# Gate logits of a fused attention and mixture-of-experts kernel: gate weights as the stationary operand, in column quarters

## What was changed

The gate is widened to 32 columns (8 of weights, the others set to zero once) and becomes the stationary operand; a chunk of `xT` is the moving one, 128 columns. Chunk c of a step writes the 32 PSUM partitions from 32c on, in the 128 columns that belong to the step's batch and half, so that the logits stand with experts on partitions. After the last step VectorE copies the 96x512 block to `lgT`, TensorE transposes it in four parts to token rows in bank `BA`, and the bias addition reads them there. One of the seven warm-up matmuls that follow is left out.

```diff
-        wg = sb("wg", [P, KC, E])
+        wg = sb("wg", [P, KC, 32])
+        lgT = sb("lgT", [NCH * 32, 4, P])
...
-            sp.dma_start(wg[:, :, :], w_gate.rearrange("(c p) e -> p c e", p=P)).then_inc(s_sml, 16)
+            sp.wait_ge(s_wgz, 1)
+            sp.dma_start(wg[:, :, 0:E], w_gate.rearrange("(c p) e -> p c e", p=P)).then_inc(s_sml, 16)
...
+            pool.memset(wg[:, :, :], 0.0).then_inc(s_wgz, 1)
...
             dve.wait_ge(s_lg, NH)
-            link(dve.tensor_tensor(lg[:, :, :], ps[:, BL, 0:NT * E].rearrange("p (t e) -> p t e", e=E),
+            dve.tensor_copy(lgT[:, :, :], ps[0:96, BL, :].rearrange("p (q i) -> p q i", i=P)).then_inc(s_lt, 1)
+            dve.wait_ge(s_ltt, 1)
+            link(dve.tensor_tensor(lg[:, :, :], ps[:, BA, 0:NT * 32].rearrange("p (t e) -> p t e", e=32)[:, :, 0:E],
                                    btok[:, :, :], ALU.add))
...
             def logits(n):
                 b, pair, half = step_of(n)
-                t0 = b * (NT // B) + half * NCH
+                cols = slice((2 * b + half) * P, (2 * b + half + 1) * P)
                 pe.wait_ge(s_xe, n + 1)
...
                 for c in range(NCH):
-                    ins = pe.matmul(ps[:, BL, (t0 + c) * E:(t0 + c + 1) * E], xT[:, n % 2, c * P:(c + 1) * P],
-                                    wg[:, pair, :], start=(n == 0 and c == 0), stop=True, skip_group_check=True)
+                    ins = pe.matmul(ps[32 * c:32 * c + 32, BL, cols], wg[:, pair, :], xT[:, n % 2, c * P:(c + 1) * P],
+                                    start=(n == 0), stop=True, skip_group_check=True)
                 ins.then_inc(s_lg, 1)
+
+            def logit_transposes():
+                pe.wait_ge(s_lt, 1)
+                for q in range(4):
+                    ins = pe.transpose(ps[:, BA, q * 96:(q + 1) * 96], lgT[:, q, :], ident[0:96, 0:96])
+                ins.then_inc(s_ltt, 1)
...
-            keep_warm(7, BO)
+            logit_transposes()
+            keep_warm(6, BO)
```

More of the change, by code:

```diff
@@ L198, in build @@
         s_lg = sem("s_lg")
+        s_wgz = sem("s_wgz")
+        s_lt = sem("s_lt")
+        s_ltt = sem("s_ltt")
         s_r = sem("s_r")
```

## The program it belongs to

```python
x = np.ascontiguousarray(attn_out.transpose(0, 2, 1, 3)).reshape(B * S, H * D)
# the gate: x is 1536x512, w_gate 512x8
logits = x @ w_gate + modality_bias[modality_id]
e_idx = np.argmax(logits, axis=1)
probs = np.exp(logits - logits.max(-1, keepdims=True))
probs /= probs.sum(-1, keepdims=True) + 1e-09
gate_w = probs[np.arange(N), e_idx]
for e in range(E):
    h = np.maximum(x[e_idx == e] @ w1[e], 0.0)
    out[e_idx == e] = gate_w[e_idx == e, None] * (h @ w2[e])
# then the second network on all tokens
h = x @ w_in
out = (h * np.clip(h + 3.0, 0.0, 6.0) / 6.0) @ w_out
```

## The kernel as it stood

| | before |
|---|---|
| median of 3 runs | 515.99 us (515.92 to 516.91) |
| profiled execution, its own time | 516.2 us |
| profiled execution, span | 514.3 us |
| mean granted TensorE clock | 0.975 |
| TensorE matmul busy | 491.5 us (96%) |
| weight loads busy | 423.0 us (82%) |
| VectorE busy | 247.4 us (48%) |
| ScalarE busy | 204.6 us (40%) |
| TensorE on the chain that ended last | 87% |
| DMA on that chain | 4% |

### Its profile

One profiled execution on the slowest core, in us unless ns is written; L12 is line 12 of the kernel. 1 busy time (PEld: TensorE's weight loads), 2 busy tenths in 40 slices (PEclk: granted clock), 3 DMA queues, 4 the chain that ended last, 5 costly groups with the idle time before them and its releaser, 6 DMA issues.

```text
span 514.3 us, 7905 instructions
## 1 busy us (share of the span) xinstructions
PE 491.5 (96%) x2931; PEld 423.0 (82%) x2935; DVE 247.4 (48%) x430; ACT 204.6 (40%) x318; POOL 47.7 (9%) x51
## 2 busy tenths in 40 slices
PE   5899995899999999999999999999999999999995
PEld 2788882689999999999888888888888888888884
DVE  2665667466543543534543554454554344454332
ACT  1344430475442524333444443344443344443331
POOL 5122213610000000000000000300000030000003
PEclk9699997799999999999999999999999999999999
DMA  5898721993324242424322233332233242220002
GB/s 165 186 362 276 242 65 47 318 371 119 143 82 164 82 160 84 141 104 137 109 82 83 82 110 130 121 132 83 82 106 133 89 159 87 83 82 1 0 1 83
DMA packets 48624, 65.38 MB, mean 127 GB/s; under 512 B 4944, under 2 KB 32592, under 8 KB 48592
## 3 DMA queue, kind: packets, MB, share of 16 engines
q1 hardware_dynamic: 39984, 55.09, 32.5%
q0 software_dynamic: 1920, 6.29, 3.4%
q10 hardware_dynamic: 6688, 3.56, 2.3%
HBM read 58.12 MB, written 6.29 MB: 125 GB/s over the span
## 4 chain that ended last, share of the span: by engine, by line
PE 87%; DMA 4%; SPq 3%; DVE 3%; POOL 1%; issue 1%; ACT 0%; POOLq 0%; DVEq 0%; ACTq 0%
PE ps L974 13%; PE ps L972 13%; PE ps L973 13%; PE ps L940 13%; PE ps L942 13%; PE ps L941 13%; PE ps L871 2%; PE ps L828 2%; PE ps L859 2%; SPq L263 1%; PE ps L855 1%; DMA w_raw<-in_moe_w 1%; PE ps L839 1%; DMA kv_in<-in_kv 1%; PE ps L879 1%
## 5 line engine op out<-in xcount | busy, mean ns | idle before, releaser
L713 DVE TENSOR_TENSOR w_lo<-w_raw,w_hi 128x1024 fp32r<-128x1024 f32 x80 | 94.7, 1222 | 66.8 <-ACT w_hi L454 66.7
L940 PE MATMUL ps<-x_hi,w_hi 128*128 128x512 f32 (+2 forms) x320 | 120.0, 375 | 1.5 <-DVE x_lo L727 1.0
L942 PE MATMUL ps<-x_hi,w_lo 128*128 128x512 f32 (+2 forms) x320 | 119.4, 373 | 0.0
L941 PE MATMUL ps<-x_lo,w_hi 128*128 128x512 f32 (+2 forms) x320 | 119.3, 373 | 0.0
L454 ACT ACTIVATE w_hi<-w_raw 128x1024 fp32r<-128x1024 f32 x80 | 80.6, 1052 | 55.6 <-PE ps L974 50.9
L784 DVE SCALAR_TENSOR_TENSOR gated<-relu,ps 128x512 f32<-128x512 f32 x48 | 33.0, 687 | 101.2 <-ACT relu L518 100.3
L518 ACT ACTIVATE relu<-ps,half 128x512 f32<-128x512 f32 x48 | 33.0, 687 | 117.7 <-PE ps L942 117.7
L972 PE MATMUL ps<-w_hi,h_hi 128*128 128x512 f32 x192 | 75.6, 394 | 0.0
L974 PE MATMUL ps<-w_hi,h_lo 128*128 128x512 f32 x192 | 75.4, 393 | 0.0
L973 PE MATMUL ps<-w_lo,h_hi 128*128 128x512 f32 x192 | 74.9, 390 | 0.0
L940 PEld LDWEIGHTS ps<-x_hi,w_hi 128*128 128x128 f32 x320 | 60.1, 188 | 10.2 <-issue 1.4
(11 more groups left out here) (127 smaller groups left out, 486.1 us busy)
## 6 DMA issues: line engine op xcount, KB each, us to landing
w_raw<-in_moe_w SPq DMA_DIRECT2D x32, 512.0 KB, 4.4
w_raw<-in_moe_w_in SPq DMA_DIRECT2D x24, 512.0 KB, 3.3
w_raw<-in_moe_w_out SPq DMA_DIRECT2D x24, 512.0 KB, 5.0
qk_in<-in_qk SPq DMA_DIRECT2D x16, 384.0 KB, 5.2
kv_in<-in_kv SPq DMA_DIRECT2D x16, 384.0 KB, 5.1
x_scratch<-xo ACTq DMA_DIRECT2D x16, 192.0 KB, 3.8
mask<-powers SPq DMA_DIRECT2D x8, 64.0 KB, 5.0
cst<-in_cst ACTq DMA_DIRECT2D x1, 404.0 KB, 5.3
```

What stands on the lines that cost most here:

```text
L713: dve.tensor_tensor(w_lo[:, p % 2, part, :], w_raw[:, p % 4, part, :], w_hi[:, p % 2, part, :].bitcast(F32), ALU.subtract).then_inc(s_wlo, 1)
L940: pe.matmul(bank_out, sh_, mh_, start=(z == 0), stop=False)
L941: pe.matmul(bank_out, sh_, ml_, start=False, stop=False)
L942: ins = pe.matmul(bank_out, sl_, mh_, start=False, stop=(z == len(pairs) - 1))
```

## On the chip

Faster: a run takes 0.56% less time than it did.

| | before | after |
|---|---|---|
| median | 516.08 us | 513.95 us |
| ratio after to before, 95% interval | | 0.9944 (0.9922 to 0.9965) |
| profiled execution, span | 514.3 us | 510.8 us |
| mean granted TensorE clock | 0.975 | 0.977 |
| TensorE matmul busy | 491.5 us | 484.4 us |

The ratio is 0.56% less time, or 2.9 us (1.8 to 4.0). Ratios are taken over all the fast runs of both kernels, so they need not be the quotient of the two medians, which lie 2.1 us apart. The forecast was made from 515.99 us; the ratio puts the kernel after at 513.1 us beside that, near the upper end of the range, and the plain median is 0.35 us above it. The gain is a little over half of the forecast 5.2 us.

A forecast was written before the change was run, and what follows sets the result against it. TensorE was taken to bound the kernel where the change acts. Logits -7.0 us, work after the last logits +1.5 and loads arriving late +0.3 gave -5.2 us, so 510.8 us, between 508.4 and 513.6.

The forecast's parts named there:

- The price of the new logits: In each attention step on TensorE, six narrow logits records at 0.055 us each take 0.33 us, 0.44 less.
- the lower price: If three column quarters overlap better than two halves, a step's logits save 8.8 us in all, at perhaps 0.22 us each.
- The step that failed first: In each step on TensorE, only the logits matmuls were priced anew, 0.44 us less; no change was priced for neighbouring transposes.
- the 0.128 us per record: Old logits on TensorE: each record takes 0.128 us because the full-width stationary paces it, though only 8 columns move.
- sixteen steps: From 28.6 us to the last logits, sixteen steps follow without a gap, and their cheaper logits give back 7.0 us.
- The tail: Between last logits and bias addition: a VectorE copy 0.69 us, four transposes 0.65, two handovers 0.15; 1.5 us added.
- Late loads: During the attention steps, loads mostly follow TensorE as it frees buffers; 0.3 us allowed for those arriving late.
- The other side: Narrow logits matmuls run one after another at 0.127 us, saving nothing: 517.5 us; chance of slower 0.07.

## Review

### Why the prediction was right in direction and too large in size

**The main cause of the 2.9 us (ratio 0.9944, 0.9922 to 0.9965).** The six records of a step's logits took 0.77 us on the chain of waits and take 0.35 us now. The old ones were paced by their weight loads, 128 columns wide: the load engine was busy for 0.74 us of the 0.77. The new loads, 32 columns wide, take 0.15 us. Narrow stationary and column quarters came together; no run tells how much each gives. Of the gain, 0.10 us a step went to one more change of the stationary's shape, and 1.32 us at the end to the copy and the transposes. The stretch that holds all of this runs from the first state products behind the last wait for a load, at about 28 us, to the bias addition behind the last logits. In the profile it went from 46.50 to 43.65 us; the 439 us behind it did not change.

**The price of the new logits: near, in part by luck.** The prediction took 0.055 us per record from the output products, which alternate between two column halves: 0.33 us a step. It is 0.35 us, but made up otherwise. When the logits of two steps were issued together, two groups back to back took 0.57 us. So six records cost 0.22 us, the lower price that the prediction also named for quarters that overlap better than halves, and the first group 0.13 us more, which is read here as the change into the narrow shape. "TensorEngine Tiling (Array Packing)" in the Trainium skill (Key Properties) says that different tiles can load weights and multiply in parallel; six records in 0.22 us, 0.037 us each, agree.

**The step that failed first: nothing but the logits was to change.** The prediction priced the new matmuls and left their neighbours as they were. But in the kernel before, logits and transposes both had a 128-wide stationary and followed each other without a change; now a 32-wide one stands ahead of the transposes, and they take 0.48 us and not 0.38. That is 0.10 us in each of the thirteen steps whose transposes lie on the chain, 1.3 us. Two runs show that the shape does it: a matmul of 8 columns put between the old logits and transposes cost 0.02 us with a 128-wide stationary and left the transposes at 0.39 us; with a 32-wide one it took 0.11 us and the transposes 0.48 us. Over the attention the narrow one cost 2.34 us more than the full-width one. With the new logits issued for two steps at a time, and so half as many changes into their shape, 1.05 us came back in the stretch, 0.91 us of it in the logits; the transposes stayed at 0.48 us, since they then follow another width in either case. The profile shows where the time goes: behind the narrow logits the load engine stands idle for 0.20 us before it loads the transposes' stationary, and behind the full-width ones it did not. "TensorEngine Tiling (Array Packing)" in the Trainium skill (Key Properties) states that changing the tiling mode drains TensorE. The runs agree, at 0.09 to 0.13 us for each change here.

The old logits had a change of their own ahead of them, from the 64-wide outputs: their last group, which follows transposes of its own width, took 0.58 us and not 0.77, and the load engine, idle for 0.17 us ahead of the other groups, was not idle ahead of it. So the 0.128 us per record that the prediction put down to the full width held a change of shape as well. No run was made for this reading.

**The second: sixteen steps.** The prediction multiplied by sixteen. The chain of waits becomes gapless at 28.6 us, behind a load of keys and values, and holds fourteen groups of logits; those of the first two steps lie ahead of that wait, where TensorE got done sooner and waited longer (1.10 us, 0.25 before). And the last group, with 0.58 us before and 0.38 after, saved 0.20. So it is 13 x 0.42 + 0.20 = 5.7 us and not 7.0; less 13 x 0.10 for the transposes it is 4.4 us, and the chain from its first state product to the last logits shows 46.40 - 42.23 = 4.17 us. The 0.2 us between them lies in two places of the chain: some 0.13 us at one group of state products at 35.2 us and 0.06 us at the first outputs of the last step (0.43 us, 0.37 before). Why they are longer is open.

**The tail: right.** 1.5 us were forecast from a 128x512 row and the old transposes; 1.32 us were measured. With the tail alone added to the kernel before, the same stretch grew by 1.33 us. Its time, ratio 0.9998 (0.9970 to 1.0025), is too coarse to show it.

**Late loads: not seen.** 0.3 us were allowed for loads that hold up the steps. On the gapless chain no piece is a load, and from 28 us to the last logits the longest gap is 0.03 us. That the open 0.2 us is about as large is chance as far as the profile shows.

**The other side** was that the narrow matmuls run one after another at 0.127 us. Six records in 0.35 us, or in 0.22 us behind a group of the same shape, rule it out.

**The sum with the measured terms:** -5.7 + 1.3 + 0.2 + 1.32 = -2.9 us, beside -7.0 + 1.5 + 0.3 = -5.2 as it was put. There is no sign that the clock took part: the granted clock was 1.00 in the stretch in both kernels, and with more warm-up matmuls in both, which held it up through the routing, they stood 3.4 us apart by their ratios and 2.83 us apart in the stretch.

### What to carry to other kernels

When a matmul is given a narrower stationary, count the changes of shape that it puts between its neighbours, at about 0.1 us each here (0.09 to 0.13), and issue matmuls of one shape together. Multiply a saving per step only by the steps on the gapless part of the chain of waits. When single runs scatter by more than the effect, measure between two marks in the trace that enclose the change, and show that the rest is the same.

### What was not expected of the hardware

- A change between stationary shapes costs TensorE about 0.10 us at a granted clock of 1.00: 0.10 us for transposes 128 wide behind logits 32 wide, and 0.18 us for going to a 32-wide stationary and back between full-width neighbours, even when the narrow matmul moves 8 columns of zeros. A full-width one in its place cost 0.02 us.
- A granted clock of 1.00 in place of 0.50 from 78 to 82 us, in the routing, did not shorten the kernel (ratio 0.9947 with it and 0.9944 without). With it, the chain from 74 to 100 us runs mostly over VectorE, the loads of the expert weights (28%) and the gather (16%, its transfers 15%).
